# One-hot products at full array width, moved steps for projection, fill and split work, and another load order around the attention stage of a fused float32 kernel

**Profiler page.** How to read it: one execution, slowest core, us unless ns; L and a number is a source line. 1 busy time by engine, 2 the same in 40 slices (tenths; PEclk the granted TensorE clock), 3 DMA queues, 4 the chain that set the end, 5 groups by cost and what they waited for, 6 DMA issues and landing times.

```text
span 731.9 us, 15824 instructions
## 1 busy us (share of the span) xinstructions
PE 696.6 (95%) x6328; PEld 615.8 (84%) x6328; DVE 414.6 (57%) x644; ACT 361.8 (49%) x634; POOL 352.1 (48%) x278
## 2 busy tenths in 40 slices
PE   4699999999999969999999999999999999999998
PEld 2466767667777759999999999999999999988886
DVE  7797887978889893442438337243232454845100
ACT  2666765766767717335363245634535446605100
POOL 4468757648678795445565000543554453410000
PEclk9679999999999999999999999999999999999999
DMA  9925774666735501000100000110011001301001
GB/s 235 235 69 136 169 171 123 171 155 157 162 111 124 117 24 59 30 30 29 57 29 1 1 0 1 33 55 30 29 30 56 29 29 43 129 1 73 29 30 43
DMA packets 30445, 55.50 MB, mean 76 GB/s; under 512 B 4656, under 2 KB 18096, under 8 KB 30384
## 3 DMA queue, kind: packets, MB, share of 16 engines
q1 hardware_dynamic: 30000, 54.20, 28.1%
q10 hardware_dynamic: 384, 0.46, 0.3%
HBM read 48.30 MB, written 3.19 MB: 70 GB/s over the span
## 4 chain that ended last, share of the span: by engine, by line
PE 85%; DVE 6%; issue 2%; POOL 1%; ACT 1%; DMA 1%; SPq 0%; DVEq 0%; POOLq 0%
PE pair_bank L1440 14%; PE pair_bank L1441 14%; PE pair_bank L1442 14%; PE pair_bank L1330 8%; PE hot_bank L1350 7%; PE hot_bank L1440 5%; PE hot_bank L1441 4%; PE hot_bank L1442 4%; DVE turned_p L1040 2%; PE bank L1395 2%; PE bank L1350 2%; PE bank L1441 2%; PE bank L1440 2%; PE bank L1442 2%; PE bank L1397 1%
## 5 line engine op out<-in xcount | busy, mean ns | idle before, releaser
L1189 DVE TENSOR_TENSOR u<-hot_bank,u 128x384 f32<-128x384 f32 x80 | 44.4, 556 | 137.0 <-ACT u L697 127.9
L697 ACT ACTIVATE u<-pair_bank 128x384 f32<-128x384 f32 x120 | 58.7, 491 | 121.9 <-PE pair_bank L1442 121.8
L739 ACT ACTIVATE prob<-pair_bank,least,matched 128x768 f32<-128x768 f32 x96 | 95.3, 993 | 46.6 <-DVE least L1014 39.0
L1330 PE MATMUL pair_bank<-mk,sq 128*128 128x386 f32 x384 | 94.8, 372 | 12.1 <-ACT prob L739 6.0
L1014 DVE TENSOR_REDUCE least<-pair_bank 128x1 f32<-128x770 f32 x96 | 91.0, 948 | 21.5 <-PE pair_bank L1330 20.8
L1040 DVE STREAM_TRANSPOSE turned_p<-prob 128x768 f32<-128x768 f32 x96 | 92.8, 967 | 11.7 <-PE bank L1350 11.3
L1330 PEld LDWEIGHTS pair_bank<-mk,sq 128*128 128x128 f32 x384 | 69.2, 200 | 35.3 <-issue 16.9
L1440 PE MATMUL pair_bank<-y_hi,g_hi 128*128 128x384 f32 x240 | 80.8, 337 | 0.0
L562 POOL TENSOR_TENSOR g_sum<-g_raw,g_raw 128x256 f32<-128x256 f32 x20 | 18.1, 907 | 111.5 <-PE hot_bank L1442 111.5
L575 POOL TENSOR_TENSOR g_raw_lo<-g_raw,g_hi 128x768 fp32r<-128x768 f32 x20 | 38.2, 1910 | 64.7 <-ACT g_hi L697 64.7
L1350 PE MATMUL hot_bank<-turned_p,v_rep 32*64 32x192 f32 x1152 | 57.7, 328 | 2.5 <-issue 1.7
(11 more groups left out here) (184 smaller groups left out, 1831.5 us busy)
## 6 DMA issues: line engine op xcount, KB each, us to landing
qk_raw<-in_qk SPq DMA_DIRECT2D x31, 384.0 KB, 6.9
v_rep<-in_v SPq DMA_DIRECT2D x48, 192.0 KB, 4.6
w_raw<-in_w SPq DMA_DIRECT2D x16, 256.0 KB, 3.8
sq<-sq SPq DMA_DIRECT2D x16, 192.0 KB, 3.3
inverse_all<-inverse_rows SPq DMA_DIRECT2D x16, 192.0 KB, 3.4
wo_raw<-in_wo SPq DMA_DIRECT2D x12, 256.0 KB, 3.4
out<-out_sb SPq DMA_DIRECT2D x12, 256.0 KB, 2.0
wo_raw<-in_wo SPq DMA_DIRECT2D x4, 512.0 KB, 8.7
```

What stands on the lines that cost most here:

```text
L697: return act.activation(dst, src, ACT.Copy)
L739: act.activation(chunks(prob[k % 2][:, :]), scored[:, :, 0:HALF], ACT.Exp, bias=least[:, k:k + 1], scale=matched[:, k:k + 1], accum_out=ro ...
L1189: dve.tensor_tensor(acc, src, acc, ALU.add).then_inc(done, 1)
L1330: mm = pe.matmul(pair_bank[k % 2][:, kc, 0:HALF + MARKS], sq[hd][:, part, q0:q0 + 128], mk[hd][:, part, kc, :], start=(part == 0), stop=(p ...
```

**Old kernel.**

| what | before |
|---|---|
| time, median of 3 runs | 733.18 us (732.06 to 734.76) |
| profiled execution, its own time and its span | 733.77 us, 731.9 us |
| busy: PE, DVE, ACT, POOL | 95%, 57%, 49%, 48% of the span |
| granted clock 0 to 16 us, 30 to 40 us, 60 to 230 us | 1.00, 0.50, 1.00 |
| waits of TensorE: for the projection matrix to land | 6.5 us, once |
| for the two mark columns (L360) | 3.1 us, once |
| for the DMA copy of the high parts of q, head 1 (sq<-sq) | 2.7 us, once |
| for the exponentials (L739) | 6.0 us, 10 times |
| 14 warm-up transposes between `bits(0)` and `hot_rows(0)` | 11.93 to 15.15 us |
| waits of VectorE from 45 to 250 us: for scores, for `values` | 18.7 us in 35, 11.3 us in 7 |

**Reference program.**

```python
# q, k, v: (2, 8, 768, 64); proj: (64, 6)
q_bits = (einsum('bhsd,dk->bhsk', q, proj) > 0); k_bits = (einsum('bhsd,dk->bhsk', k, proj) > 0)
q_bucket = sum(q_bits * 2 ** arange(6), -1);     k_bucket = sum(k_bits * 2 ** arange(6), -1)
mask = q_bucket[:, :, :, None] == k_bucket[:, :, None, :]
scores = where(mask, q @ k.T / sqrt(64), -1e9)
attn = exp(scores - max(scores)); attn = attn / (sum(attn) + 1e-09)
x = (attn @ v) laid out as (1536, 512)
# first block of layers: w1, w2 (512, 1024), w3 (1024, 1024), w_out (1024, 512)
x = ((x @ w1) * (x @ w2) @ w3) @ w_out
# second: w_gate, w_val (512, 1536), w_out (1536, 512)
out = (sigmoid(x @ w_gate) * (x @ w_val)) @ w_out
```

**Patch.** The one-hot operand `hot` becomes two arrays of 128 rows with zeros in the other half, so that `hot_rows` contracts over all 128 rows, twice. In the first pair the projection matrix is the first load on ScalarE's queue; the doubled high part of q of heads 0 and 1 is written by ScalarE from the raw data and no longer by a DMA copy; the high and low parts of k of head 0 go from VectorE to GpSimd; `bits(2)` is one step later; 22 warm-up transposes stand first, 10 instead of 14 ahead of `hot_rows(0)`, and 14 behind it. The loads have another order. In pairs 1 to 7 the first `fill` tile is at step 6 and none at step 11, `bits` and `code` of head 2p+4 move from steps 9 and 10 to step 11, and `keep_wp` moves from step 0 of the next pair to step 11. Behind the last pair the low parts of T3 move from VectorE to GpSimd and into the last pair, the high parts of B22 from GpSimd to ScalarE, and `attention_out` stands ahead of the low parts of T1.

```diff
--- before.py
+++ after.py
@@ -56,7 +56,7 @@
 
 SCALE = 1.0 / float(np.sqrt(D))
 PEN = float(2 ** 60)
-WARM = (10, 14)
+WARM = (22, 10, 14)
 
 
 
@@ -71,7 +71,7 @@
 SUM_AT = {T1: 1, T3: 2, T2: 3, T4: 4}
 LOW_ORDER = (B11, T3, T1, B22, T2, B21, T4)
 X_HI_ORDER = ((T2, 0), (T2, 1), (T1, 0), (T1, 1), (B21, 0), (B21, 1), (T4, 0), (T4, 1))
-X_LOW_ORDER = ((T3, 0), (T3, 1), (T2, 0), (T2, 1), (T1, 0), (T1, 1), (B21, 0), (B21, 1), (T4, 0), (T4, 1))
+X_LOW_ORDER = ((T2, 0), (T2, 1), (T1, 0), (T1, 1), (B21, 0), (B21, 1), (T4, 0), (T4, 1))
 PAIRS1, PAIRS3 = KF // 2, KF2 // 2
 
 
@@ -108,11 +108,12 @@
         shift = at("shift", [128, 1], F32, CONST + 1408)
         zeros = at("zeros", [128, 1, 1], F32, CONST + 1440)
         least = at("least", [128, STEPS], F32, CONST + 1024)
+        scratch = at("scratch", [128, 1], F32, CONST + 1152)
         matched = at("matched", [128, STEPS], F32, CONST + 1088)
-        hot = at("hot", [128, 2, D], F32R, XLO + 35 * KB)
-        q_scale = at("q_scale", [128, 1], F32, XLO + 35 * KB + 512)
-        k_scale = at("k_scale", [128, 1], F32, XLO + 35 * KB + 544)
-        found = at("found", [128, 2, 1, 1], F32, XLO + 35 * KB + 576)
+        hot = at("hot", [128, 2, 2, D], F32R, XLO + 35 * KB)
+        q_scale = at("q_scale", [128, 1], F32, CONST + 1280)
+        k_scale = at("k_scale", [128, 1], F32, CONST + 1312)
+        found = at("found", [128, 2, 1, 1], F32, CONST + 1344)
         rowsum = at("rowsum", [128, STEPS], F32, CONST + 1216)
 
         sums_eps = at("sums_eps", [128, STEPS], F32, CONST + 1536)
@@ -238,7 +239,7 @@
         def sem(name):
             return ctx.enter_context(nc.semaphore(name))
 
-        first_parts, first_marked = sem("first_parts"), sem("first_marked")
+        first_parts, first_k, first_marked = sem("first_parts"), sem("first_k"), sem("first_marked")
         zeroed, consts_ready, proj_loaded = sem("zeroed"), sem("consts_ready"), sem("proj_loaded")
         shift_loaded, scales_set, hot_set = sem("shift_loaded"), sem("scales_set"), sem("hot_set")
         pattern_set, marks_zeroed = sem("pattern_set"), sem("marks_zeroed")
@@ -268,7 +269,7 @@
         x_sum4_begun, x_t2_taken = sem("x_sum4_begun"), sem("x_t2_taken")
         x_hi_early, x_low_early = sem("x_hi_early"), sem("x_low_early")
         x_hi_done, x_ready = sem("x_hi_done"), sem("x_ready")
-        x_t3_done, x_b11_done = sem("x_t3_done"), sem("x_b11_done")
+        x_t3_done, x_b11_done, x_t3_low = sem("x_t3_done"), sem("x_b11_done"), sem("x_t3_low")
         h_hi_done, h_ready = sem("h_hi_done"), sem("h_ready")
         wp_hi_done, wp_ready = sem("wp_hi_done"), sem("wp_ready")
         x2_mm, x2_kept, sums_done = sem("x2_mm"), sem("x2_kept"), sem("sums_done")
@@ -349,7 +350,8 @@
                 eng.wait_ge(q_lo_done, n)
                 eng.wait_ge(k_lo_done, n)
             else:
-                eng.wait_ge(first_parts, 3)
+                eng.wait_ge(first_parts, 1)
+                eng.wait_ge(first_k, 2)
 
         def mark(eng, n, done):
 
@@ -368,6 +370,8 @@
                 if n > 2:
                     split_done(sp, n - 3)
                     sp.wait_ge(bits_done, n - 2)
+                if n in (3, 4):
+                    sp.wait_ge(doubled[n - 3], 16)
                 head = slice(D * (n % 2), D * (n % 2) + D)
                 for rows in (UP, DOWN):
                     sp.dma_start(raw(n)[rows, :, :], qk_d[n // 2, head, :, :]).then_inc(raw_loaded[n % 3], 16)
@@ -411,8 +415,8 @@
 
             def pair(p):
 
-                double_q(2 * p + 1)
                 if p > 0:
+                    double_q(2 * p + 1)
                     write_rows(p)
                     spread_rows(p)
                 if p + 2 < PAIRS:
@@ -440,16 +444,15 @@
 
             sp.dma_start(raw(0)[UP, :, :], qk_d[0, UP, :, :]).then_inc(raw_loaded[0], 16)
             load_raw(1)
+            load_raw(2)
             load_wo1(0)
             load_w3(0, 0)
-            double_q(0)
-            load_raw(2)
             load_wo1(1)
-            load_w3(0, 1)
+            load_raw(3)
             load_wo1(2)
             load_wo1(3)
+            load_w3(0, 1)
             load_v(0)
-            load_raw(3)
             for p in range(PAIRS - 1):
                 pair(p)
             double_q(HEADS - 1)
@@ -630,6 +633,11 @@
                 pool.wait_ge(x_sums_done, 2)
                 pool.wait_ge(x_done, 2 * (PAIRS - 2))
                 x_sum(T2, T3, B11, ALU.add)
+                for side in range(2):
+                    pool.wait_ge(x_t3_done, side + 1)
+                    pool.wait_ge(x_sums_done, side + 3)
+                    pool.tensor_tensor(x_low(T3, side), x_raw(T3, side), x_high(T3, side).bitcast(F32),
+                                       ALU.subtract).then_inc(x_t3_low, 1)
                 pool.wait_ge(hot_mm, 2 * HEADS)
                 pair_raw_low(0, 0)
                 for side in range(2):
@@ -641,8 +649,6 @@
                 pool.wait_ge(s_done, STEPS * PAIRS)
                 pool.wait_ge(x_sums_done, 4)
                 x_sum(T1, B22, T2, ALU.subtract)
-                for side in range(2):
-                    rounded(x_high(B22, side), x_raw(B22, side)).then_inc(x_hi_early, 1)
                 for side in range(2):
                     pool.wait_ge(x_hi_early, side + 1)
                     pool.wait_ge(x_sums_done, side + 5)
@@ -663,6 +669,13 @@
                 pool.memset(mk[hd][:, 0, :, HALF:HALF + MARKS].bitcast(F32), 0.0).then_inc(marks_zeroed, 1)
                 pool.memset(mk[hd][UP, 1, :, HALF:HALF + MARKS].bitcast(F32), 0.0).then_inc(marks_zeroed, 1)
             pool.wait_ge(marks_zeroed, 4)
+            landed(pool, 0)
+            pool.tensor_tensor(k_part(0, ALL, 0), chunks(raw(0)[:, 1, :]),
+                               k_scale[:, :].rearrange("p (a b) -> p a b", a=1).broadcast_to([128, KC, HALF]),
+                               ALU.mult).then_inc(first_k, 1)
+            pool.wait_ge(first_k, 1)
+            pool.tensor_tensor(k_part(0, UP, 1), chunks(raw(0)[UP, 1, :]), k_part(0, UP, 0).bitcast(F32),
+                               ALU.subtract).then_inc(first_k, 1)
             for p in range(PAIRS - 1):
                 pair(p)
             last_pair()
@@ -774,20 +787,24 @@
             def pair(p):
                 first, last = p == 0, p == PAIRS - 1
                 for k in range(STEPS):
-                    if not first and k == 0:
-                        keep_wp(p - 1)
+                    if p == 1 and k == 0:
+                        keep_wp(0)
                     if not first and k == 6:
                         keep_x(p - 1, 0)
                         keep_x(p - 1, 1)
+                        keep_x(p - 1, 3)
                     if k + 1 < STEPS:
                         exp(p, k + 1)
                     elif not last:
                         exp(p + 1, 0)
                     if not first and k == 6:
                         keep_x(p - 1, 2)
-                        keep_x(p - 1, 3)
+                    if not first and k == STEPS - 1:
+                        keep_wp(p)
                     if first and k == 2:
                         hot_q_rows(1)
+                        act.wait_ge(q_hi_odd, 1)
+                        act.activation(q_part(1, UP, 1), raw(1)[UP, 0, :], ACT.Copy, scale=SCALE).then_inc(doubled[1], 16)
                     if first and k == 3:
                         hot_k_rows(1)
                     if not last and k == 4:
@@ -813,16 +830,17 @@
                     if last and STEPS - 3 <= k < STEPS - 1:
                         x_operand_high(*X_HI_ORDER[k - STEPS + 3])
                     if last and k == STEPS - 1:
-                        keep_wp(p)
                         pair_raw_high(1, 1)
 
 
+            act.dma_start(pr[:, :, :], proj_d[:, :, :]).then_inc(proj_loaded, 16)
             act.dma_start(raw(0)[DOWN, :, :], qk_d[0, UP, :, :]).then_inc(raw_loaded[0], 16)
-            act.dma_start(pr[:, :, :], proj_d[:, :, :]).then_inc(proj_loaded, 16)
             for hf in range(2):
                 act.dma_start(shift[64 * hf:64 * hf + 64, :], shift_d[:, :]).then_inc(shift_loaded, 16)
             act.wait_ge(scales_set, 4)
+            copy(scratch[:, :], q_scale[:, :])
             q_high(0)
+            act.activation(q_part(0, UP, 1), raw(0)[UP, 0, :], ACT.Copy, scale=SCALE).then_inc(doubled[0], 16)
             hot_q_rows(0)
             hot_k_rows(0)
             exp(0, 0)
@@ -886,6 +904,8 @@
             x_operand_high(T1, 0)
             kept1(0, 0, 1, u_x)
             x_operand_high(T1, 1)
+            for side in range(2):
+                copy(x_high(B22, side), x_raw(B22, side)).then_inc(x_hi_early, 1)
             kept2(0, 0, 0, u_x)
             kept2(0, 0, 1, u_x)
             kept4(0, 0, 0, u_x)
@@ -1049,11 +1069,7 @@
 
             def x_operand_low(q, side):
 
-                if q == T3:
-                    dve.wait_ge(x_t3_done, side + 1)
-                    dve.wait_ge(x_sums_done, 3 + side)
```

(44 more changed lines are left out.)

**Effect.** Run time went down by 1.4%.

The changed kernel took 724.3 us (median of 4 runs, 723.8 to 725.19) where the kernel before took 733.5 us in as many runs beside it: ratio 0.9859, 95% interval 0.9832 to 0.9886. The forecast was 723 us with 718 to 728 around it. The profiled executions span 722.4 us after and 731.9 us before, 9.5 us apart. The three measures of the gain are not the same: the two medians lie 9.2 us apart, the ratio makes 10.3 us of 733.5, the traces 9.5 us.

The account below looks back on a forecast made before the run. Three places were taken to bound the time where the change acts: the start, the pairs and the part behind the last pair. Their gains, 2.5 + 3 + 4.5 = 10 us, gave 723 us, range 718 to 728.

Parts of the forecast that it names:

- to wait no more from about 290 us on: Rest of the kernel: TensorE never waits there and the change touches nothing, so what is won earlier should reach the end.
- 0.45 us to be won in each pair: Pair starts: one 0.7 us tile moved into the catch-up, bits replacing fill at step 11; 7 pairs, 3 us.
- strongest other side: Pairs: late bits at step 11 hold codes, stopping VectorE and v products 1.5 us in each of 7; about 736 us.
- 4.5 us behind the last pair: After the last pair: TensorE's waits of 4.3 and 0.9 us nearly all go, less 0.7 us given back.
- 0.7 us for T1's low parts: Behind the last pair: amount given back because T1's low parts arrive just in time.
- The start: First pair: products could start near 12.5 us and scores near 16 us, 2.5 us less.
- the copy's end as zero net: Head 1: the 2.7 us copy wait goes, but marks ended 0.7 us before it and ScalarE's write costs 0.95 us.
- the load of the shift column: Start: this load may still hold the codes near 12 us, so no more than 2.5 us was taken.
- the full-width one-hot products: Pairs: contracting over all 128 rows costs about the same as before, 0 us.

**Why the prediction was right in its sum and wrong in two of its terms.**

**The main cause.** The kernel is 9.5 us shorter mostly because TensorE no longer waits for the last attention output behind the attention stage. With that part of the change alone the kernel before fell by 7.1 us (ratio 0.9903, interval 0.9872 to 0.9934). In the whole change the trace gives 7.5 us behind the last exponential, 3.5 us at the start, and takes 1.5 us back inside the pairs. The forecast had 4.5, 2.5 and a gain of 3 us; its 10 us came out right by luck, because it had 3 us too little behind the last pair, 1 us too little at the start and 4.5 us too much inside the pairs. It also took TensorE to wait no more from about 290 us on; two waits of 0.4 and 0.6 us, near 378 and 387 us before, stand there, the same in both kernels, and change nothing.

**The step that failed: 0.45 us to be won in each pair.** The forecast reckoned that one fill tile moved into the catch-up behind the v products, and bits in the place of fill at step 11, would let TensorE reach the next pair sooner; how 0.45 us follows from these pieces it did not say. TensorE does get there sooner, but VectorE then has nothing to work on: its code at step 11 stands, in VectorE's order, ahead of the second maximum of the next pair, and waits for the bits.

Timeline of VectorE at the start of pair 4, kernel after (start, length, engine, line, operation, idle before and releaser).

```profile
135.22 0.97 DVE L1060 STREAM_TRANSPOSE turned_p<-prob 128x768 f32<-128x768 f32 x1
137.53 0.62 DVE L1104 TENSOR_SCALAR codes<-bank,shift 128x384 fp32r<-128x384 f32 x1 [1.34 <-PE bank L1377]
138.06 0.95 DVE L1034 TENSOR_REDUCE least<-pair_bank 128x1 f32<-128x770 f32 x1
```

Timeline of TensorE in the same stretch.

```profile
136.61 0.85 PE L1377 MATMUL bank<-qk_raw,pr 64*32 64x384 f32 x8
137.39 0.97 PE L1341 MATMUL pair_bank<-mk,sq 128*128 128x386 f32 x4
...
140.30 0.98 PE L1341 MATMUL pair_bank<-mk,sq 128*128 128x386 f32 x4 [0.60 <-ACT prob L752]
...
143.28 0.98 PE L1341 MATMUL pair_bank<-mk,sq 128*128 128x386 f32 x4 [0.52 <-ACT prob L752]
```

The late maximum makes two exponentials late, and TensorE, which sets the pace while it does the v products, stands idle for 0.60 and 0.52 us. Steps 0 to 5 of a pair take 14.8 us where they took 14.1. The forecast named this as its strongest other side, at 1.5 us a pair and about 736 us (its own terms add up to 736.7); it was true at half that size, and hidden in part by the work that left step 11. With only bits and code put back, steps 0 to 5 fell to 13.32 us in each pair, pairs 2 to 5 took 114.6 us for 117.3, and the kernel's ratio was 0.9829 (against 0.9859, with intervals that overlap, so it is the traces that show it).

**The fill tiles alone won nothing either.** With bits and code put back but fill still early, steps 0 to 5 are 0.55 us shorter than with all moves put back (13.32 for 13.87), and steps 6 to 11 are 0.9 us longer on average (15.32 for 14.44). Work was carried over the pair's middle, not removed. With every move inside the pairs put back, the ratio was 0.9813 (0.9776 to 0.9849), against 0.9859 (0.9832 to 0.9886) for the whole change: the intervals overlap, but steps 0 to 5 are 0.9 us shorter in every pair and steps 6 to 11 no longer, so by the traces the kernel is better without this part of the change. One piece of it does pay: the last fill tile ends 1.6 us behind the last exponential where it ended 2.2 us behind it, because step 11 has no fill any more (2.2 us again with every move put back).

**The step that was mis-sized: 4.5 us behind the last pair.** The forecast counted the two waits, 4.3 and 0.9 us, less 0.7 us for T1's low parts. The waits did go, though 0.6 us of TensorE's time in the products of T2, at 261.2 us, went to a pause for which the profile shows no releaser, so that these products and the wait behind them took 4.7 us less, not 5.2. What it left out is what the wait did to the clock. Before, TensorE stood idle from 266.9 to 271.2 us, and from 271 to 276 us its granted clock was 0.66, a mean between its two levels: the first products of T3 ran at 1.2 GHz and started 0.32 us apart, those behind them 0.175 us apart at 2.4 GHz. With 38 transposes that nobody reads in the place of the idle stretch, the clock stayed at 1.00 and the twelve products took 2.2 us for 3.6, though they had to wait for the attention output as before. In the changed kernel they took 2.1 us, 1.5 us less than before. The page "TensorE: Matmul & The Clock Gate" of the Trainium skill (Part 1) says that an idle TensorE falls back to the lower of two clocks and comes back under load; the trace agrees. The remaining 1.3 us of the 7.5 stand ahead of the wait and are no merit of this part: 0.6 us is the fill tile that left step 11, and 0.7 us goes with pauses that no run ties to the change: the last v products take 9.2 us with one such pause in them, 9.9 us before with two. (Over all kernels they take from 8.4 us with none to 10.2 us with two; with the part behind the last pair alone, 10.1 us.) The 0.7 us given back for T1's low parts did not appear: TensorE goes from T3 to T1 without a gap.

**The start: near in size, by another route.** The forecast let the first scores come 2.5 us sooner, at 16 us, and gave nothing for the DMA copy of the high part of q of head 1, whose wait of 2.7 us the change removes. In the two traces set side by side the first scores start at 15.90 us for 18.57 and pair 1 begins 3.5 us sooner. But how early the first scores start doesn't decide this. In the five kernels with the old start they start anywhere from 16.76 to 18.77 us, and the first scores of head 1, half a pair later, start at 33.45 to 33.62 us in every one of them, when the copy lands, 13.9 to 14.0 us after its issue (the profile names the copy as releaser in four of the five). In the three kernels in which ScalarE writes that part of q they start at 29.66, 30.32 and 30.72 us, behind the marks. These are the lines of the kernel before and of the changed one:

```profile
33.51 3.21 PE L1330 MATMUL pair_bank<-mk,sq 128*128 128x386 f32 x8 [2.75 <-DMA sq<-sq]
```

```profile
29.66 1.63 PE L1341 MATMUL pair_bank<-mk,sq 128*128 128x386 f32 x4 [3.60 <-DVE mk L362]
```

So by these traces the earlier start would have won nothing with the copy left in place, and the forecast, which counted the copy's end as zero net, had the gain under the wrong item. No run changed the copy alone, or the start alone. How much the start gives also differs by execution: four kernels that enter the first pair on the old plan began pair 1 at 49.6 to 49.7 us, and the one with the full-width products at 48.5. Two that enter it on the new plan and do the same work up to there began it at 46.8 and 49.5 us, with a granted clock of 1.00 and 0.51 between 42 and 48 us; the 3.5 us of the traces is the good case.

**What held the codes.** The forecast suspected the load of the shift column to hold the codes near 12 us. In the profiled execution of the changed kernel the codes start at 11.97 us, as soon as VectorE is through with two casts of the one-hot operand, 1.69 and 1.54 us long, where one cast took 0.23 us before. Each starts 0.01 to 0.06 us behind a product of GpSimd of 1.67 or 1.47 us and ends just behind it; one of these products is part of the k work that the change moved to GpSimd. The page "SBUF — State Buffer" of the Trainium skill ("SBUF: two separate sides") says that a cast of VectorE in its two-port mode and a GpSimd operation exclude each other for the length of the instruction, the later one waiting; these two pairs of rows agree with it. So do the other executions: with bits and code put back, or all moves inside the pairs, q and k landed 2.5 to 3 us later, GpSimd was not yet at work, and the same two casts took 0.22 us each. There the shift column did hold the codes, as the forecast had thought, until 12.46 and 13.01 us. The line with bits and code put back:

```profile
12.46 0.62 DVE L1104 TENSOR_SCALAR codes<-bank,shift 128x384 fp32r<-128x384 f32 x1 [3.40 <-DMA shift<-in_shift]
```

**A small gain counted as none: the full-width one-hot products.** The forecast gave them 0 us. Changed alone, they took 0.17 us off steps 0 to 5 of each pair; from the scores ahead of them to the fill behind them is 1.05 us for 1.16. That is 1.2 us if all seven pairs have it. The times, a ratio of 0.9971 (0.9944 to 0.9999), agree but don't show it: a kernel that only added 19 useless transposes had 0.9983.

**What stays open.** With all pair moves put back, pairs 2 to 5 took 113.3 us; the kernel before with full-width products alone, whose pairs have the same steps, took 115.8. Part of the 2.5 us are pauses of 0.2 to 0.9 us inside the v products, for which the profile shows no releaser: in pairs 2 to 5 they add up to 0.9 us in the first and 2.7 us in the second. The changed kernel has 1.7 us of them there, with bits and code put back it has 1.1. Less the pauses the four pairs take 115.5 us in the changed kernel, 113.4 with bits and code put back and 112.3 with all moves put back (an estimate, by taking one from the other), so the order of the three stays. In the kernel before, one such pause, at 156.9 us, falls just behind a stretch in which the DMA engines are loaded (a share of 0.92 from 150 to 153.5 us), with one packet of instructions loaded between 153.5 and 157 us, but no run was made to show that one brings the other.

**What to carry to other kernels.**

Before an instruction is put later in an in-order engine's stream, look at what stands behind it there: a code that nobody needs soon held the maximum that everybody needed, because its own input now came last. Before an earlier start is counted as won, look for the next thing that the stage waits for: here a copy that landed at the same time whatever came before it. When a wait of TensorE of several microseconds is removed, count also the slow-clock products behind it, which here added a third to the wait of 4.3 us. And a sum that comes out right is no proof of its terms: the lead, read at the same instruction in both traces every few tens of microseconds, showed a part of the change that was better undone.

**What the runs showed of the hardware that was not expected.**

- Transposes of 128x128 back to back behind other work started about 0.11 us apart (38 in 4.3 us), while the 22 at the very start took 4.96 us, 0.22 us apart, in a stretch for which the profile gives a granted clock of 1.00. The eight products of the first bits took 1.50 us in the kernel before, where the profile gives 1.00, and 1.50 us also with all moves put back, where it gives 0.50; with bits and code put back they took 0.85 us at 1.00. So the clock that is given ahead of the first change of the record is not to be trusted, and the kernel before ran its first products at the lower level.
- Behind 2.2 us of transposes and an idle stretch of 2.1 us the clock fell as it did behind an idle stretch of 4.3 us (0.68 and 0.66 from 271 to 276 us).
- Two casts of 64x128 elements took 1.69 and 1.54 us beside GpSimd products, seven times the 0.22 us that the same two casts took in three kernels where no GpSimd product ran beside them.
